# Another order for the later two thirds of a stage list (attention, a Fourier block with experts, and a gated convolution block, in one kernel)

**Profile.** How to read it: one execution, slowest core, us unless ns; L and a number is a source line. 1 busy time by engine, 2 the same in 40 slices (tenths; PEclk the granted TensorE clock), 3 DMA queues, 4 the chain that set the end, 5 groups by cost and what they waited for, 6 DMA issues and landing times.

```text
span 803.0 us, 14912 instructions
## 1 busy us (share of the span) xinstructions
PE 784.8 (98%) x5900; PEld 698.5 (87%) x5900; DVE 445.5 (55%) x842; ACT 289.1 (36%) x841; POOL 273.7 (34%) x363
## 2 busy tenths in 40 slices
...
GB/s 172 214 169 111 139 48 62 47 113 93 16 133 19 56 85 46 1 69 63 1 218 5 34 47 19 1 66 0 66 1 2 1 53 1 65 2 0 54 1 65
DMA packets 102765, 47.35 MB, mean 59 GB/s; under 512 B 83856, under 2 KB 93096, under 8 KB 102696
## 3 DMA queue, kind: packets, MB, share of 16 engines
...
## 4 chain that ended last, share of the span: by engine, by line
PE 76%; DVE 1%; DMA 1%; issue 0%; ACT 0%; SPq 0%; DVEq 0%
PE banks L966 17%; PE banks L945 17%; PE banks L1063 13%; PE banks L1080 12%; PE banks L923 5%; PE banks L907 4%; PE banks L866 2%; PE banks L808 1%; DMA w2braw<-in_moe_w_ch 1%; PE banks L735 1%; PE banks L768 1%; PE banks L835 1%; PE banks L792 1%; PE banks L988 0%; PE banks L754 0%; PE banks L780 0%
## 5 line engine op out<-in xcount | busy, mean ns | idle before, releaser
L1523 DVE SCALAR_TENSOR_TENSOR hw<-banks,hw 128x512 fp32r<-128x512 f32 (+1 forms) x40 | 25.5, 638 | 143.0 <-ACT hw L1207 143.0
L945 PE MATMUL banks<-unw,w1bH 128*128 128x512 f32 (+1 forms) x320 | 90.7, 368 | 0.0
L966 PE MATMUL banks<-hw,w2bH 128*128 128x512 f32 (+1 forms) x320 | 90.7, 368 | 0.0
L1207 ACT ACTIVATE hw<-banks 128x512 fp32r<-128x512 f32 (+1 forms) x40 | 22.2, 555 | 148.6 <-PE banks L945 148.5
L1063 PE MATMUL banks<-x2H,wiL 128*128 128x288 f32 x256 | 75.4, 295 | 0.0
L1063 PE MATMUL banks<-x2L,wiH 128*128 128x288 f32 x256 | 75.4, 295 | 0.0
L1063 PE MATMUL banks<-x2H,wiH 128*128 128x288 f32 x256 | 75.4, 294 | 0.0
L1885 POOL TENSOR_TENSOR accw<-accw,rstd_bc 128x512 f32<-128x512 f32 (+1 forms) x20 | 23.2, 1185 | 130.7 <-DVE accw L1540 50.4
L966 PEld LDWEIGHTS banks<-hw,w2bH 128*128 128x128 f32 x320 | 58.1, 189 | 10.1
L945 PEld LDWEIGHTS banks<-unw,w1bH 128*128 128x128 f32 x320 | 58.0, 189 | 10.1
L945 PE MATMUL banks<-unw,w1bL 128*128 128x512 f32 (+1 forms) x160 | 58.8, 368 | 0.0
...
## 6 DMA issues: line engine op xcount, KB each, us to landing
...
```

The lines of the kernel that those rows point to most:

```text
L945: last = nc.tensor.matmul(wide_bank(m)[:, width(k)], w[wp][:, t, P * m:P * m + P], unw[:, SLOT[t], xp, width(k)], start=(t == 0 and i == 0 ...
L966: last = nc.tensor.matmul(acc_bank(d)[:, width(k)], w[wp][:, m, P * d:P * d + P], h_wide(p)[:, m % 2, xp, width(k)], start=(m == 0 and i = ...
L1207: nc.scalar.activation(h_wide(p)[:, m % 2, 0, cols], wide_bank(m)[:, cols], ACT.Relu).then_inc(hwH_ok, 1)
L1523: nc.vector.scalar_tensor_tensor(h[:, m % 2, 1, cols], wide_bank(m)[:, cols], 0.0, h[:, m % 2, 0, cols].bitcast(F32), ALU.max, ALU.subtrac ...
```

**Starting point.**

| what | before |
|---|---|
| median of three runs | 805.99 us |
| profiled execution: its time, its span | 805.17 us, 803.0 us |
| TensorE (PE) busy | 784.8 us, 98% of the span |
| VectorE (DVE) busy | 445.5 us, 55% |
| ScalarE (ACT) busy | 289.1 us, 36% |
| GpSimd (POOL) busy | 273.7 us, 34% |
| granted TensorE clock, mean | 0.997 |
| PE busy from 160 us to 450 us | 286.8 of 290 us |

**Reference program.**

```python
# 1. attention: two softmaxes per head, added
out = repeat(softmax(mean4(q) @ mean4(k).T / 8) @ mean4(v), 4) \
    + softmax(where(abs(i - j) < 4, q @ k.T / 8, -1e9)) @ v
x = out.transpose(0, 2, 1, 3).reshape(4, 576, 512)
# 2. Fourier mixing and experts
u = x + real(fft(fft(x, axis=1), axis=2))
un = (u - mean(u, -1)) / sqrt(var(u, -1) + 1e-6)
x2 = u + maximum(un @ w_ch1, 0) @ w_ch2          # 512 -> 2048 -> 512
# 3. gated convolution block
h = maximum(x2 @ w_in, 0)                        # 512 -> 1024
c = sum over 3 taps of conv_w * shifted h
out = (h * sigmoid(c)) @ w_out                   # 1024 -> 512
```

**Change tried.** The stage list is written anew. From the first expansions of the experts on (`expand.0.0`) the stages of each engine stand in another order; ahead of that only the interleaving of different engines' stages differs in the text. Stages that an engine passed over anyway (`flip_q` and `flip_k` of the pairs from 6 on) are gone from the text. No function is changed. Two places of the list, before (-) and after (+):

```diff
@@ the first expansions @@
-    score_d.7 low_u.0.2 keep_pd.6 low_u.0.3 flip_q.8 mask.7.0 expand.0.0 top_l.7.0 keep_q.8 mask.7.1 top_d.7
-    flip_k.8 relu.0.0 fold.5 exp_d.7 split.0.0 load_k.9 keep_k.8 expand.0.1 load_vg.7 pool_k.8 load_q.9
-    low_w1.0.1 contract.0.0 relu.0.1 exp_l.7.0 split.0.1 pooled.6 low_w1.0.2 weigh.6.0 expand.0.2 keep_up.6
...
+    score_d.7 round_u.0.3 low_u.0.1 exp_l.7.0 mask.7.1 expand.0.0 low_u.0.2 low_u.0.3 top_d.7 top_l.7.1 relu.0.0
+    exp_d.7 split.0.0 expand.0.1 low_w1.0.1 keep_pd.6 pooled.6 relu.0.1 pool_v.7 weigh.6.0 split.0.1 expand.0.2
+    low_w1.0.2 keep_up.6 exp_l.7.1 keep_k.8 contract.0.0 join.6.0 relu.0.2 load_k.9 invert.7.0 invert.7.1
...
@@ the last part of the list @@
-    split_w.0.1 low_w1.1.0 sum.0.0 expand_w.0.2 means.0.0 relu_w.0.2 contract_w.0.1 centre.0.0 split_w.0.2
-    means.0.1 expand_w.0.3 centre.0.1 square.0 contract_w.0.2 relu_w.0.3 round_w1.1.1 split_w.0.3 sum.0.1
-    expand_w.0.4 low_w1.1.1 vars.0 relu_w.0.4 contract_w.0.3 sum.1.0 split_w.0.4 means.1.0 expand_w.0.5
...
-    low_w.1.3 sum.2.0 expand_w.1.0 means.2.0 relu_w.1.0 contract_w.0.7 centre.2.0 split_w.1.0 keep_w
-    expand_w.1.1 store_w means.2.1 relu_w.1.1 load_w2.1.1 contract_w.1.0 split_w.1.1 centre.2.1 square.2
-    expand_w.1.2 load_w2.1.2 load_w2.1.3 round_w2.1.1 contract_w.1.1 relu_w.1.2 split_w.1.2 low_w2.1.0
-    expand_w.1.3 sum.2.1 vars.2 relu_w.1.3 contract_w.1.2 sum.3.0 means.3.0 expand_w.1.4 centre.3.0 split_w.1.3
-    means.3.1 relu_w.1.4 contract_w.1.3 split_w.1.4 centre.3.1 low_w2.1.1 square.3 expand_w.1.5 contract_w.1.4
-    relu_w.1.5 split_w.1.5 sum.3.1 expand_w.1.6 vars.3 relu_w.1.6 round_w2.1.2 contract_w.1.5 var_eps
-    split_w.1.6 root round_w2.1.3 rstd expand_w.1.7 round_w1.1.3 low_w2.1.2 low_w1.1.3 flip_rstd contract_w.1.6
-    relu_w.1.7 keep_rstd low_w2.1.3 store_rstd split_w.1.7
+    expand_w.0.2 means.0.0 relu_w.0.2 means.0.1 contract_w.0.1 split_w.0.2 centre.0.0 centre.0.1 contract_w.0.2
+    square.0 expand_w.0.3 sum.0.1 expand_w.0.4 relu_w.0.3 split_w.0.3 vars.0 relu_w.0.4 contract_w.0.3 sum.1.0
...
+    means.2.0 means.2.1 expand_w.1.3 centre.2.0 centre.2.1 contract_w.1.2 square.2 relu_w.1.3 sum.2.1
+    round_w2.1.2 expand_w.1.4 split_w.1.3 vars.2 relu_w.1.4 round_w1.1.2 split_w.1.4 contract_w.1.3 sum.3.0
+    low_w1.1.2 expand_w.1.5 means.3.0 relu_w.1.5 means.3.1 contract_w.1.4 centre.3.0 centre.3.1 low_w2.1.0
+    expand_w.1.6 square.3 split_w.1.5 sum.3.1 contract_w.1.5 relu_w.1.6 split_w.1.6 vars.3 contract_w.1.6
+    var_eps root rstd flip_rstd expand_w.1.7 keep_rstd store_rstd relu_w.1.7 round_w1.1.3 split_w.1.7 low_w2.1.1
+    round_w2.1.3 low_w2.1.2 low_w2.1.3 low_w1.1.3
```

More of the change, by code:

```diff
@@ L87 @@
 PLAN = [(name, *(int(x) for x in args)) for name, *args in (stage.split(".") for stage in """
[L88 to L121, removed]
@@ L122 @@
-    load_vw.6 score.7.0 keep_up.5 mix_p.0.3 join.5.0 flip_p.6.0 flip_p.6.1 keep_p0.6 weigh.5.1 pool_k.7 fold.4
-    round_u.0.0 score.7.1 keep_p1.6 low_u.0.0 round_u.0.1 flip_pd.6 join.5.1 round_u.0.2 low_u.0.1 round_u.0.3
-    score_d.7 low_u.0.2 keep_pd.6 low_u.0.3 flip_q.8 mask.7.0 expand.0.0 top_l.7.0 keep_q.8 mask.7.1 top_d.7
-    flip_k.8 relu.0.0 fold.5 exp_d.7 split.0.0 load_k.9 keep_k.8 expand.0.1 load_vg.7 pool_k.8 load_q.9
-    low_w1.0.1 contract.0.0 relu.0.1 exp_l.7.0 split.0.1 pooled.6 low_w1.0.2 weigh.6.0 expand.0.2 keep_up.6
@@ L127 @@
[L127 to L151, removed]
@@ L152 @@
-    flip_p.10.0 top_d.11 norm_d.10 expand.2.0 keep_p0.10 exp_d.11 fold.9 top_l.11.0 flip_p.10.1 relu.2.0
-    contract.1.7 keep_p1.10 split.2.0 exp_l.11.0 flip_pd.10 keep_acc.1 expand.2.1 keep_pd.10 mask.11.1
-    store_acc.1 invert.11.0 flip_q.12 relu.2.1 top_l.11.1 contract.2.0 keep_q.12 split.2.1 pool_v.11 exp_l.11.1
-    flip_k.12 expand.2.2 norm_l.11.0 load_vg.12 pooled.10 load_vw.11 pool_q.12 relu.2.2 split.2.2 weigh.10.0
-    keep_k.12 contract.2.1 keep_up.10 invert.11.1 join.10.0 norm_d.11 flip_p.11.0 expand.2.3 pool_v.12
@@ L157 @@
-    contract.2.2 relu.2.3 split.2.3 pool_k.12 norm_l.11.1 weigh.10.1 score.12.0 join.10.1 load_vw.12 keep_p0.11
-    score.12.1 fold.10 score_d.12 expand.2.4 top_d.12 load_k.13 mask.12.0 exp_d.12 load_vg.13 top_l.12.0
-    flip_p.11.1 load_q.13 contract.2.3 keep_p1.11 relu.2.4 split.2.4 flip_pd.11 mask.12.1 expand.2.5 fold_d.2.0
-    keep_pd.11 pooled.11 relu.2.5 weigh.11.0 contract.2.4 keep_up.11 exp_l.12.0 join.11.0 split.2.5 top_l.12.1
-    weigh.11.1 expand.2.6 join.11.1 fold.11 flip_q.13 relu.2.6 contract.2.5 keep_q.13 load_q.14 split.2.6
@@ L162 @@
-    fold_d.2.1 flip_k.13 fold_q.2.0 expand.2.7 round_u.3.0 fold_s.2 round_u.3.1 round_u.3.2 low_u.3.0 feat.2.0.0
-    exp_l.12.1 low_u.3.1 fold_d.2.2 contract.2.6 keep_cos.2.0 relu.2.7 fold_q.2.1 feat.2.1.0 round_u.3.3
-    feat.2.2.0 keep_cos.2.1 feat.2.0.1 keep_cos.2.2 low_u.3.2 feat.2.1.1 split.2.7 keep_sin.2.0 invert.12.0
-    feat.2.2.1 keep_sin.2.1 low_u.3.3 invert.12.1 seq.2.0.0 keep_sin.2.2 keep_k.13 norm_d.12 seq.2.0.1 turn.2.0
-    expand.3.0 keep_qs.2.0 norm_l.12.0 mix.2.0 norm_l.12.1 seq.2.1.0 relu.3.0 pool_v.13 flip_p.12.0 pool_k.13
@@ L167 @@
-    seq.2.1.1 keep_p0.12 seq.2.2.0 keep_qs.2.1 mix.2.1 contract.2.7 turn.2.1 pool_q.13 flip_p.12.1 keep_acc.2
-    seq.2.2.1 keep_p1.12 flip_pd.12 keep_qs.2.2 store_acc.2 mix.2.2 seq.2.3.0 keep_pd.12 load_k.14 split.3.0
-    seq.2.3.1 load_vg.14 load_vw.13 expand.3.1 keep_qs.2.3 mix.2.3 flip_q.14 relu.3.1 score.13.0 split.3.1
-    load_q.15 score.13.1 mask.13.0 score_d.13 keep_q.14 contract.3.0 top_d.13 pool_q.14 mask.13.1 exp_d.13
-    top_l.13.0 flip_k.14 mix_p.2.2 expand.3.2 keep_k.14 load_k.15 exp_l.13.0 top_l.13.1 pooled.12 invert.13.0
@@ L172 @@
-    weigh.12.0 norm_l.13.0 score.14.0 keep_up.12 pool_v.14 relu.3.2 join.12.0 score.14.1 exp_l.13.1 mask.14.0
-    weigh.12.1 split.3.2 contract.3.1 invert.13.1 load_vg.15 join.12.1 norm_d.13 load_vw.14 flip_p.13.0
-    top_l.14.0 expand.3.3 pool_k.14 norm_l.13.1 fold.12 score_d.14 relu.3.3 exp_l.14.0 contract.3.2 top_d.14
-    split.3.3 invert.14.0 flip_p.13.1 keep_p0.13 expand.3.4 keep_p1.13 exp_d.14 flip_pd.13 contract.3.3
-    keep_pd.13 relu.3.4 split.3.4 pooled.13 weigh.13.0 pool_v.15 expand.3.5 flip_q.15 relu.3.5 mix_p.2.3
@@ L177 @@
-    contract.3.4 split.3.5 keep_q.15 mask.14.1 keep_up.13 top_l.14.1 flip_k.15 pool_q.15 join.13.0 exp_l.14.1
-    expand.3.6 keep_k.15 pool_k.15 score.15.0 norm_l.14.0 relu.3.6 score.15.1 split.3.6 mask.15.0 weigh.13.1
-    mask.15.1 contract.3.5 top_l.15.0 load_vw.15 invert.14.1 exp_l.15.0 top_l.15.1 norm_l.14.1 flip_p.14.0
-    norm_d.14 expand.3.7 keep_p0.14 round_u.4.0 round_u.4.1 invert.15.0 round_u.4.2 low_u.4.0 flip_p.14.1
-    round_u.4.3 low_u.4.1 relu.3.7 contract.3.6 low_u.4.2 exp_l.15.1 join.13.1 low_u.4.3 fold.13 score_d.15
@@ L182 @@
-    split.3.7 keep_p1.14 expand.4.0 top_d.15 exp_d.15 flip_pd.14 contract.3.7 relu.4.0 invert.15.1 keep_pd.14
-    split.4.0 pooled.14 keep_acc.3 weigh.14.0 norm_d.15 expand.4.1 keep_up.14 join.14.0 norm_l.15.0 norm_l.15.1
-    weigh.14.1 relu.4.1 flip_p.15.0 join.14.1 contract.4.0 split.4.1 fold.14 keep_p0.15 flip_p.15.1 expand.4.2
-    keep_p1.15 flip_pd.15 relu.4.2 split.4.2 contract.4.1 keep_pd.15 pooled.15 fold_d.3.0 weigh.15.0 expand.4.3
-    keep_up.15 join.15.0 weigh.15.1 relu.4.3 split.4.3 contract.4.2 join.15.1 fold.15 load_w1.1.0 load_w1.1.1
@@ L187 @@
-    expand.4.4 load_w1.1.2 load_w1.1.3 fold_d.3.1 store_acc.3 contract.4.3 relu.4.4 fold_q.3.0 fold_s.3
-    feat.3.0.0 split.4.4 feat.3.1.0 fold_d.3.2 feat.3.2.0 keep_cos.3.0 keep_cos.3.1 expand.4.5 fold_q.3.1
-    keep_cos.3.2 feat.3.0.1 turn.3.0 feat.3.1.1 add_w1.0 keep_sin.3.0 relu.4.5 feat.3.2.1 keep_sin.3.1 split.4.5
-    seq.3.0.0 keep_sin.3.2 seq.3.0.1 add_w1.1 contract.4.4 keep_qs.3.0 mix.3.0 seq.3.1.0 add_w1.2 seq.3.1.1
-    expand.4.6 keep_qs.3.1 mix.3.1 turn.3.1 seq.3.2.0 add_w1.3 seq.3.2.1 wmeans.1.0 keep_qs.3.2 relu.4.6 mix.3.2
@@ L192 @@
-    seq.3.3.0 split.4.6 mix_p.3.2 seq.3.3.1 centre_w1.1.0 contract.4.5 keep_qs.3.3 mix.3.3 expand.4.7 mix_p.3.3
-    contract.4.6 relu.4.7 load_w2.1.0 round_w.0.0 split.4.7 round_w.0.1 low_w.0.0 contract.4.7 round_w.0.2
-    low_w.0.1 low_w.0.2 wmeans.1.1 round_w.0.3 low_w.0.3 keep_acc.4 expand_w.0.0 centre_w1.1.1 store_acc.4
-    expand_w.0.1 relu_w.0.0 split_w.0.0 centre_w1.1.2 contract_w.0.0 centre_w1.1.3 relu_w.0.1 round_w1.1.0
-    split_w.0.1 low_w1.1.0 sum.0.0 expand_w.0.2 means.0.0 relu_w.0.2 contract_w.0.1 centre.0.0 split_w.0.2
@@ L197 @@
-    means.0.1 expand_w.0.3 centre.0.1 square.0 contract_w.0.2 relu_w.0.3 round_w1.1.1 split_w.0.3 sum.0.1
-    expand_w.0.4 low_w1.1.1 vars.0 relu_w.0.4 contract_w.0.3 sum.1.0 split_w.0.4 means.1.0 expand_w.0.5
-    means.1.1 relu_w.0.5 contract_w.0.4 round_w2.1.0 split_w.0.5 centre.1.0 centre.1.1 expand_w.0.6 square.1
-    contract_w.0.5 relu_w.0.6 split_w.0.6 sum.1.1 expand_w.0.7 round_w.1.0 round_w.1.1 low_w.1.0 round_w.1.2
```

(81 more changed lines are left out.)

35 lines of the change are left out of this document (added).

**After the run.** The edit saved 0.59% of the run time.

| | before | after |
|---|---|---|
| median of eight runs each | 805.42 us (803.06 to 807.35) | 800.48 us (799.68 to 803.13) |
| ratio, 95% interval | | 0.9941 (0.9923 to 0.9958) |
| span of the profiled execution | 803.0 us | 797.5 us |
| TensorE busy | 784.8 us | 784.2 us |
| granted TensorE clock, mean | 0.997 | 0.999 |

The changed kernel is 4.9 us faster. TensorE does the same work in both; what went is, in sum, time in which it stood or ran at half clock.

A forecast was written before the change was run, and what follows sets the result against it. The prediction took TensorE to bound the kernel where the change acts. It summed 806.0 - 3.0 (largest wait and its clock) + 0.8 (new wait at the end) to about 803.8 us, range 799 to 809 us.

The forecast's parts named there:

- The kernel is bound by TensorE: From 160 to 450 us TensorE is busy 286.8 of 290 us; a new order can only remove or make waits.
- The largest wait and its half clock: Ahead of the first batch's variance: 1.25 us wait and about 1.7 us of clock vanish, minus 3.0 us.
- The forecast's other reason: At that variance: VectorE no longer has to serve a split ahead of the sum; part of the minus 3.0 us.
- the other waits: TensorE's remaining 2.1 us of waits from 125 to 470 us: no gain counted, as places waiting now were tight by chance.
- A new wait of 0.5 to 1 us at the flip of the reciprocal root: End of list: one group (2.7 us) instead of two covers a root and seven small steps; 0.8 us added in the sum.
- The way to slower: Batches 2 and 3 and the root's flip each wait and lose clock: 812 us; chance 0.17 for slower by over 0.5%.

**Why the prediction was right, and where its reasons were wrong.**

The main cause of the gain is a blocked queue on ScalarE: a rounding of weights whose DMA had not landed stood ahead of a relu that was ready. ScalarE stood 2.36 us for that DMA. Behind the relu stood its split and a sum on VectorE, and for that sum TensorE waited 1.25 us at the variance of the third batch; behind that wait the clock ran at half for 3.4 us (0.83 on average over 10 us), which is 1.7 us of work lost. With the rounding alone moved behind that relu in the old order, the kernel took 802.04 us against 804.96 us (0.9961, 0.9945 to 0.9977): 2.9 us less, where the whole change took 4.9 us off.

The rest is the front of the list (up to `expand.4.7`), about 1.8 us by TensorE's start times. The two shares do not simply add, because the clock's 1.7 us went with either. With the new order of the front and the old order of the stages behind it the wait was still there (1.24 us), no half clock followed it, and the kernel took 801.66 us, 3.3 us less. With that one rounding moved as well it took 800.10 us; the whole change beside it took 800.07 us.

- **The kernel is bound by TensorE, so only its waits can be won: right.** It was busy for 784.8 us before and 784.2 us after; the spans differ by 5.5 us.
- **The time, 803.8 us with 799 to 809: the range held, the gain was undersized.** Forecast were 2.2 us less; measured 4.9 us less, 0.59%, just over the bound of 0.5% for which the chance was put at 0.27. Of the 2.7 us between them, 0.8 us is a cost at the end of the list that did not come, and about 1.8 us is the front, which the sum left out.
- **The largest wait and its half clock would go, 1.25 + 1.7 = 3.0 us: the size was right, the reason wrong, so this term came out by luck.** The forecast took the wait for the first batch's and held that a fourth group of matmuls between mean and variance would cover it. It was the third batch's, where the new order has three groups instead of four, and its variance does not wait (370.96 us). With the number of groups untouched and one rounding moved on another engine, the wait went too. The forecast's other reason, that VectorE no longer has to serve a split ahead of the sum, does hold for the third batch, but it was not needed: with the rounding moved the split still stood there. What counted was when the sum was ready, 367.09 us instead of 369.27 us with that one move, not how much work lay ahead of its user.
- **Of the other waits, 2.1 us from 125 to 470 us, nothing was counted on: right for those, but the list of waits began too late.** Those waits went, one of 1.1 us came, and between 121 us and `expand.4.7` at 298 us the same stages took 176.23 us before and 176.44 us after. But the order changes from 82 us on, and the largest wait of the front, 1.75 us at 119.82 us, lay ahead of the listed stretch. The front gained about 1.8 us, all of it there. This is the term that the sum lacked.
- **A new wait of 0.5 to 1 us at the flip of the reciprocal root: it did not come.** Only one group stands between last variance and flip, but the steps between took 1.6 us: the rows below are of VectorE after the change, from the reading of the variances (`var_e`) at 387.80 to the last step's end at 389.42 us, and TensorE came to the flip at 390.48 us.

```profile
387.80 0.18 DVE L1567 TENSOR_SCALAR var_e<-banks 96x24 f32<-96x24 f32 x1 [2.05 <-PE banks L986]
388.27 0.30 DVE L1572 RECIPROCAL inv<-root 96x24 f32<-96x24 f32 x1 [0.29 <-ACT root L1209]
...
389.24 0.18 DVE L1580 TENSOR_TENSOR rstd<-newton,inv 96x24 f32<-96x24 f32 x1
```

- **The way to slower, that the third and fourth batch would wait as the first had: it did not happen**, since it rested on the same count of groups. The sums were ready about 1.5 us ahead at the third batch (369.44 against 370.96 us) and at the fourth (385.15 against 386.67 us).

What stays open: which of the front's moves bring the 1.8 us. By the start times it is the wait of 1.75 us that went, but no single move was found that does it. With a split alone put ahead of a fold there, the wait of 1.75 us at one expansion turned into one of 1.1 us at the next, and 0.5 us was left by the start times.
